# Low parts of the weights: one GpSimd subtraction of 1024 columns in place of four of 256

**Trace summary.** One profiled execution on the slowest core, in us unless ns is written; L12 is line 12 of the kernel. 1 busy time (PEld: TensorE's weight loads), 2 busy tenths in 40 slices (PEclk: granted clock), 3 DMA queues, 4 the chain that ended last, 5 costly groups with the idle time before them and its releaser, 6 DMA issues. The chain is left out here.

```text
span 2079.5 us, 29859 instructions
## 1 busy us (share of the span) xinstructions
PE 2037.2 (98%) x10611; PEld 1841.7 (89%) x10611; DVE 1430.5 (69%) x2456; ACT 931.8 (45%) x1708; POOL 1163.4 (56%) x1519
## 2 busy tenths in 40 slices
PE   6889999999999999999999999999999999999999
PEld 5878999999999999999999998999999999998988
DVE  3664776666666776666666778776666666678876
ACT  5884334333333333333333377533333333477775
POOL 2344665545545565555555657675555554557653
PEclk8997999999999999999999999999999999999999
DMA  7431222212222222222212222322221222222221
GB/s 149 91 76 43 70 62 72 71 62 71 71 62 72 71 61 62 81 61 63 80 61 63 80 61 61 96 77 62 70 73 61 71 72 61 72 67 66 92 71 52
DMA packets 159555, 147.69 MB, mean 71 GB/s; under 512 B 64688, under 2 KB 126384, under 8 KB 159408
## 3 DMA queue, kind: packets, MB, share of 16 engines
q1 hardware_dynamic: 159408, 145.79, 24.3%
HBM read 141.05 MB, written 4.72 MB: 70 GB/s over the span
## 5 line engine op out<-in xcount | busy, mean ns | idle before, releaser
L486 POOL TENSOR_TENSOR w_lo<-w_raw,w_hi 128x256 fp32r<-128x256 f32 x480 | 354.1, 768 | 752.3 <-ACT w_hi L822 752.3
L1088 DVE SCALAR_TENSOR_TENSOR acc<-psum,prob_eps,acc 128x512 f32<-128x512 f32 x516 | 386.9, 750 | 276.0 <-PE psum L695 270.1
L693 PE MATMUL psum<-w_hi,h_hi 128*128 128x512 f32 x1440 | 563.2, 391 | 0.6 <-issue 0.6
L695 PE MATMUL psum<-w_hi,h_lo 128*128 128x512 f32 x1440 | 563.4, 391 | 0.0
L694 PE MATMUL psum<-w_lo,h_hi 128*128 128x512 f32 x1440 | 561.4, 390 | 0.0
L634 PE MATMUL psum<-x_hi_a,w_hi 128*128 128x384 f32 x1296 | 439.2, 339 | 4.1 <-DVE c L1055 3.4
L637 PE MATMUL psum<-x_hi_a,w_lo 128*128 128x384 f32 x1296 | 439.0, 339 | 0.0
L636 PE MATMUL psum<-x_lo_a,w_hi 128*128 128x384 f32 x1296 | 437.6, 338 | 0.0
L479 POOL TENSOR_TENSOR w_lo<-s_tmp,w_hi 128x256 fp32r<-128x256 f32 x480 | 358.3, 777 | 0.0
L695 PEld LDWEIGHTS psum<-w_hi,h_lo 128*128 128x128 f32 x1440 | 270.3, 188 | 58.0
L693 PEld LDWEIGHTS psum<-w_hi,h_hi 128*128 128x128 f32 x1440 | 270.3, 188 | 43.9 <-issue 0.9
(11 more groups left out here) (115 smaller groups left out, 2800.5 us busy)
## 6 DMA issues: line engine op xcount, KB each, us to landing
w_raw<-in_moe_w_dram SPq DMA_DIRECT2D x192, 512.0 KB, 3.6
w_raw<-in_moe_w_in_dram SPq DMA_DIRECT2D x24, 512.0 KB, 3.4
w_raw<-in_moe_w_out_dram SPq DMA_DIRECT2D x24, 512.0 KB, 3.7
v_l<-in_v_dram SPq DMA_DIRECT2D x24, 128.0 KB, 3.5
out_dram<-acc SPq DMA_DIRECT2D x2, 1536.0 KB, 6.8
raw_l_q<-in_q_dram SPq DMA_DIRECT2D x16, 144.0 KB, 3.3
raw_l_k<-in_k_dram SPq DMA_DIRECT2D x16, 144.0 KB, 3.6
raw_s_q<-in_q_dram SPq DMA_DIRECT2D x16, 144.0 KB
```

The costliest lines, as they stand in the source:

```text
L486: pool.tensor_tensor(w2_lo[n % 2][piece], w2_raw[piece], w2_hi[n % 2][piece].bitcast(f32), ALU.subtract).then_inc(w2_lo_s, 1)
L693: pe.matmul(dst, h_hi[:, i, kk, js], w2_hi[s][:, i, :], start=(i == 0), stop=False)
L695: mm = pe.matmul(dst, h_lo[:, i, kk, js], w2_hi[s][:, i, :], start=False, stop=(i == 1))
L1088: ins = dve.scalar_tensor_tensor(a, y, 1.0 if bare else gate_of(n, j), a, ALU.mult, ALU.add)
```

**Old kernel.**

| what | us |
|---|---|
| median of three runs | 2068.33 |
| lowest and highest | 2066.6 and 2081.29 |
| the profiled execution's own time | 2081.29 |
| its span | 2079.5 |
| TensorE matmul busy | 2037.2 (98%) |
| TensorE weight load busy | 1841.7 (89%) |
| VectorE busy | 1430.5 (69%) |
| GpSimd busy | 1163.4 (56%) |
| ScalarE busy | 931.8 (45%) |

**Reference program.**

```python
def _moe_ref(x, w_gate, w1, w2):            # x: (2304, 512), 8 experts, F = 1024
    logits = x @ w_gate
    logits = logits - logits.max()
    P = np.exp(logits)
    for _ in range(8):
        P /= P.sum(1, keepdims=True) + 1e-09
        P /= P.sum(0, keepdims=True) + 1e-09
        P *= N / E
    for e in range(E):
        h = np.maximum(x @ w1[e], 0.0)
        out += P[:, e:e + 1] * (h @ w2[e])

def _moe2_ref(x, w_in, w_out):              # (2304, 512) @ (512, 2048) @ (2048, 512)
    h = x @ w_in
    g = np.where(h > 0.0, h, np.exp(np.minimum(h, 0.0)) - 1.0)
    return g @ w_out
```

**Patch.** In each unit the four subtractions for the combined blocks become one over the same 1024 columns, and the four for `w2_lo` become one as well. Each now signals once where four signals stood, and the waits count accordingly.

```diff
             def load_w2(n):
                 wait(sp, w2_hi_s, n)
-                wait(sp, w2_lo_s, 4 * n)
+                wait(sp, w2_lo_s, n)
...
                 wait(pool, w1_hi_s, 3 * n)
-                wait(pool, w1_lo_s, 4 * n)
+                wait(pool, w1_lo_s, n)
...
             def split_s_lo(n):
                 pool.wait_ge(w1_hi_s, 3 * n + 3)
                 pool.wait_ge(s_made, 4 * n + 4)
-                for j in range(4):
-                    pool.tensor_tensor(w1_lo[n % 2][:, 3 + j, :, :], s_tmp[:, j, :, :],
-                                       w1_hi[n % 2][:, 3 + j, :, :].bitcast(f32), ALU.subtract).then_inc(w1_lo_s, 1)
+                pool.tensor_tensor(w1_lo[n % 2][:, 3:7, :, :], s_tmp[:, :, :, :],
+                                   w1_hi[n % 2][:, 3:7, :, :].bitcast(f32), ALU.subtract).then_inc(w1_lo_s, 1)
 
             def split_w2_lo(n):
                 pool.wait_ge(w2_hi_s, n + 1)
-                for j in range(4):
-                    piece = (slice(None), j // 2, slice((j % 2) * (DM // 2), (j % 2 + 1) * (DM // 2)))
-                    pool.tensor_tensor(w2_lo[n % 2][piece], w2_raw[piece], w2_hi[n % 2][piece].bitcast(f32),
-                                       ALU.subtract).then_inc(w2_lo_s, 1)
+                pool.tensor_tensor(w2_lo[n % 2][:, :, :], w2_raw[:, :, :], w2_hi[n % 2][:, :, :].bitcast(f32),
+                                   ALU.subtract).then_inc(w2_lo_s, 1)
...
             def p6(n):
                 x_ready(n, P6)
-                pe.wait_ge(w1_lo_s, 4 * n + 4)
+                pe.wait_ge(w1_lo_s, n + 1)
...
                 if j == 0:
-                    pe.wait_ge(w2_lo_s, 4 * n + 4)
+                    pe.wait_ge(w2_lo_s, n + 1)
                     pe.wait_ge(h_lo_s, 4 * n + H21)
```

**Estimate beforehand.** TensorE, busy for 2037.2 of 2079.5 us, was taken to bound the kernel; GpSimd's saving lay off the path, so the terms summed to 0 us. The forecast was 2068 us, no change, range 2061 to 2079 us.

**Outcome.** The edit cost 0.68% of the run time.

The change made the kernel slower by 12.8 us: 2080.86 us (median of seven runs, 2079.24 to 2090.1) against 2068.06 us (seven runs, 2066.6 to 2081.29). The ratio is 1.0068, with a 95% interval of 1.0045 to 1.0092. The forecast was no change, 2061 to 2079 us.

A forecast was written before the change was run, and what follows sets the result against it.

The forecast's parts named there:

- GpSimd's own gain: GpSimd, both runs of four in 120 units: each 0.3 to 0.4 us shorter, 70 to 90 us less of 1163.4 us busy.
- Nobody reads the low parts too late: The single signal comes where the fourth came; every reader already waited for all four, so nobody loses an early start.
- The rows speak against it: Dismissal of VectorE being held up: its accumulation takes 0.75 us beside GpSimd's run and 0.75 us with GpSimd idle.
- sum of 0 us: Whole kernel: GpSimd's saving is off the path and an earlier weight load doesn't help TensorE, so 0 us change.
- that rival: Long GpSimd subtractions hold up VectorE, its unit work growing from 11 to 16 us: 2120 us; slower by over 1%, 0.03.
- TensorE's small waits: TensorE, steady part: longest wait, on VectorE's c block, totals 3.4 us in four waits; none is for GpSimd.

**Why the prediction was wrong.**

**The main cause.** In the ELU units VectorE's subtraction for the last low part of the hidden activations reads both operands from SBUF, and it is issued while GpSimd subtracts for the second-layer weights. It then waits until the GpSimd operation under way has ended. With four GpSimd operations of 256 columns it found a gap at once (0.56 us); with one of 1024 columns it took 2.15 us. Where the same unit also splits the next phase's activations, a subtraction of the same kind that meets GpSimd's second long operation (1.97 against 1.23 us), VectorE's results for the first layer come 1.5 us later (8.44 against 6.92 us from one combination to the next), and TensorE, which had no slack there, waits. TensorE's waits for that combination grew from 0.7 to 10.1 us, and the two ELU phases that have a phase behind them took 303.2 us against 291.6 us, 11.7 us of the 12.8 us lost. With all subtractions long, but the one for the second-layer weights started after VectorE's, the kernel took 2069.5 us and those phases 292.6 us, though the split of the activations still took 1.66 to 2.04 us in nine of ten such units. So the wait of the hidden activations' subtraction is what the loss hangs on; with only the second-layer subtraction long, and so that wait alone, about half of it is there (2074.65 us).

The Trainium skill, "SBUF — State Buffer", states the rule: by its section "Who interferes with whom" a VectorE instruction with two SBUF inputs contends with a GpSimd instruction that reads SBUF, and by its "Summary: rules for kernel authors" the second one to be issued is blocked until the first finishes. The trace agrees: the blocked subtraction, which began 0.67 us into a GpSimd operation of 2.40 us, ended 0.4 us behind it. "Who interferes with whom" also has it that, outside VectorE's two-port modes, one SBUF input doesn't contend; the trace agrees here too, with the accumulation at 0.68 us under that very operation.

**GpSimd's own gain: right in kind, too small.** 70 to 90 us less busy time was forecast, and 127.9 us was measured (1163.4 to 1035.5 us); one subtraction of 1024 columns takes 2.45 us, as estimated (2.5 us). The forecast took the runs of four from one unit, at 2.89 and 2.82 us; over all 120 units they were longer, 2.95 and 2.99 us in the mean (354.1 and 358.3 us of busy time). That TensorE waits for none of GpSimd's results was right.

**Nobody reads the low parts too late: right.** With the subtraction held back until VectorE was done, the low parts came later still, and the kernel took 2069.5 us.

**The step that failed: "The rows speak against it".** The prediction named the very mechanism, a long GpSimd subtraction that holds up VectorE, and dismissed it by one VectorE operation, the accumulation, at 0.75 us with GpSimd busy or idle; so its sum of 0 us had nothing for VectorE, where the traces show 11.7 us. That operation reads one operand from PSUM and one from SBUF. It can't stand for operations with both operands in SBUF, of which one in the ELU units went from 0.56 to 2.15 us. The trace of before already had the warning: the mean of `prob_eps<-prob_eps,row_inv` was 774 ns with 309 ns at the least, and `h_lo<-elu,h_hi` had a median of 870 ns and a maximum of 2107 ns. The unit it was read from was one of the expert network, where the subtractions for the hidden activations that read two SBUF operands fall outside GpSimd's run; the prediction has no row of an ELU unit.

**The price of that rival was far off.** It supposed that VectorE is held up twice in each of 120 units, for the whole length, and came to 50 us more. One operation in each of 23 units met the long subtraction every time (35.9 us more VectorE time, counted against 0.56 us each), and only where VectorE also split activations did the delay reach TensorE: in the six units of the third ELU phase that split none, the same operation took up to 2.15 us, VectorE still sat idle for 0.20 to 0.76 us before the next combination in five of them, and the six took 93.1 us as before.

**TensorE's small waits said nothing of VectorE's slack.** The prediction gave TensorE's longest wait, 3.4 us in all, as the sign that TensorE bounds the kernel. TensorE hardly waited before, but in the ELU units that split activations VectorE was idle only 0 to 0.54 us ahead of the combination that TensorE needs. A delay of 1.5 us goes through such a cushion. One long subtraction in place of both cost less: with only the second-layer subtraction long 2074.65 us, and by the trace 5.7 us in the two phases; with only that of the combined blocks long 2.9 us by the trace. Both together cost 11.7 us, more than the sum of 8.6 us.

Left open: the kernel with only the combined blocks' subtraction long had a median of 2079.33 us, more than its trace explains, with a mean clock of 0.988 to 0.992 in six of ten runs; why the clock was lower there isn't known. Nor is it shown why the two long subtractions together cost 3 us more than the two costs added up. Of the 1.1 us between the 12.8 us and the 11.7 us most goes with the clock of the runs: in those with a mean clock of 0.996 or more the two kernels are 12.1 us apart.

**What to carry to other kernels.**

Before merging small GpSimd operations into long ones, list the VectorE operations with two SBUF operands that can be issued during them: a long operation on an engine with time to spare (here over 6 us idle in a unit) can cost the busy one most of its length (here 1.6 of 2.4 us), while small pieces let it in. Look for it in the minimum, median and maximum of a VectorE line, not in one operation of another kind, and look at each phase of the program for itself. If the long operation is wanted, start it behind the VectorE operation that it would block. Here that took the loss away and won nothing over the short pieces (2069.5 against 2068.29 us).

**What was unexpected of the hardware.**

- Under one and the same GpSimd subtraction (2.40 us), a VectorE operation with one SBUF operand took 0.68 us, and the next, with two, 2.15 us in place of 0.56 us.
- With GpSimd's work in pieces VectorE gets in between: GpSimd's run of four took 3.23 us there, against 2.89 us in a unit where no such subtraction fell into it (one piece took 1.15 us in place of 0.74), and VectorE's subtraction stayed at 0.56 us. With one long piece VectorE bears the wait.
- Less GpSimd busy time (by 127.9 us) went with more VectorE busy time (by 31.8 us).
